# A gated recurrence with two dense layers: r and v loaded in head order, transposes in half rows, fewer output transfers

## The diff under test

- r and v are loaded with their heads in the order of the input, one transfer for each half of the partitions instead of two. The transposes of both then take one head of one half at a time (64x64), the second of each two as a product with the unit matrix.
- The transposes of w, a, b, dn and st work on 64 rows at a time and write the two banks of a pair. PSUM is four pairs instead of three pairs and two singles.
- `xT` is laid out as (chunk, batch, time), so y goes out in two transfers a group with 512 contiguous bytes instead of four with 256. The dense layers' x loads are cut in two, eight transfers instead of four.
- k loads move from ScalarE's queue to the sync queue; the product for k (`kn`) moves from GpSimd to VectorE; the copies `bk` move from VectorE to ScalarE.
- The tables of the order, `BANK`, `SOLVE_FROM` and `SOLVE_AT` are new.

```diff
@@ load_x
-        src = xT[rows, :].rearrange("d (b s) -> d b s", b=B)[:, :, bass.ds(n * C, C)]
-        sp.dma_start(x[parts, k, :].rearrange("p (b t) -> p b t", b=B), src).then_inc(loaded, 16)
+        for half in range(C // CH):
+            src = xT[rows, bass.ds(n * TOK + half * (B * CH), B * CH)]
+            dst = x[parts, k, :].rearrange("p (b c t) -> p b c t", b=B, t=CH)[:, :, half, :]
+            sp.dma_start(dst, src.rearrange("d (b t) -> d b t", b=B)).then_inc(loaded, 16)
@@ attention
-        pair = [ctx.enter_context(nc.psum_tensor(f"pair{i}", [P, 2, 512], F32)) for i in range(3)]
-        single = [ctx.enter_context(nc.psum_tensor(f"single{i}", [P, 1, 512], F32)) for i in range(2)]
+        pair = [ctx.enter_context(nc.psum_tensor(f"pair{i}", [P, 2, 512], F32)) for i in range(4)]
@@ the steady tables
             "PE": [("g", 0), ("p", 0), ("gs", 0), ("qt", 0), ("a", 9), ("w", 11), ("z", 0), ("dn", 10), ("ys", 0),
-                   ("k", 1), ("vz", 0), ("yt", 0), ("n", 9), ("st", -1), ("rr", 0), ("r", 2), ("b", 10), ("ak", 1),
-                   ("xy", 0)],
-            "SP": [("load v1", 1), ("load v0", 1), ("system", 8), ("load r0", 2), ("solved", 1), ("load r1", 2),
-                   ("dense", -1), ("unit", 8), ("y", -1), ("inverse", 1)],
+            "PE": [("g", 0), ("p", 0), ("gs", 0), ("qt", 0), ("a", 9), ("w", 11), ("z", 0), ("dn", 10), ("k", 1),
+                   ("ys", 0), ("vz", 0), ("yt", 0), ("n", 9), ("st", -1), ("rr", 0), ("ak", 1), ("r", 2), ("xy", 0),
+                   ("b", 10)],
+            "ACT": [("r", 1), ("load a0", 9), ("rates", 1), ("b", 9), ("p", 0), ("gs", 0), ("qt", 0), ("w", 11),
+                    ("z", 0), ("k", 1), ("load b1", 11), ("vz", 0), ("bk", 1), ("load w0", 12), ("load b0", 11),
+                    ("st", -1), ("dense", -1), ("inverse", 0), ("load a1", 10), ("load w1", 13)],
+            "DVE": [("ak", 0), ("inverse", 0), ("x", -1), ("y", -1), ("kn", 1), ("scan", 10), ("a", 9), ("dn", 10),
+                    ("dense", -1), ("n", 9), ("rr", 0), ("bn", 10)],
+            "SP": [("dense", -2), ("system", 8), ("load v1", 1), ("solved", 1), ("load k0", 2), ("load v0", 1),
+                   ("unit", 8), ("load r0", 2), ("y", -1), ("inverse", 1), ("load k1", 2), ("load r1", 3)],
...
-        SOLVE_FROM, SOLVE_AT = [3, 3, 5, 5, 5, 5, 8], 8
+        SOLVE_FROM, SOLVE_AT = [3, 6, 5, 5, 5, 7, 6], 11
-        BANK = {"g": 2, "p": 3, "qt": 3, "a": 1, "w": 4, "z": 0, "dn": 3, "ys": 1, "k": 2, "vz": 0, "n": 2, "st": 4,
-                "rr": 0, "r": 3, "b": 4, "ak": 2}
+        BANK = {"g": 2, "p": 3, "qt": 3, "a": 1, "w": 2, "z": 0, "dn": 3, "ys": 1, "k": 2, "vz": 0, "n": 2, "st": 3,
+                "rr": 0, "r": 3, "b": 0, "ak": 2, "fp": 2, "qf": 0}
@@ load
-                if n in ("r", "v"):
-                    for s in range(2):
-                        eng.dma_start(by_parity(n, g, j)[:, s], src.rearrange("(p s) t e -> s t p e", s=2)[s])\
-                            .then_inc(loaded[n][g % NATS[n]], 16)
-                else:
-                    eng.dma_start(natural(n, g)[rows(j)], src.rearrange("h t e -> t h e"))\
-                        .then_inc(loaded[n][g % NATS[n]], 16)
+                into = vz[g % NATS["v"]][:, 0, j, :, 0:D] if n == "v" else natural(n, g)
+                eng.dma_start(into[rows(j)], src.rearrange("h t e -> t h e"))\
+                    .then_inc(loaded[n][g % NATS[n]], 16)
@@ store, the output transfers of a group
-                for j in range(2):
-                    n0 = (2 * (g % 2) + j) * S + g // 2 * CH
-                    for s in range(2):
-                        dst = xT.rearrange("(p s e) n -> s e p n", s=2, e=D)[s, :, :, n0:n0 + CH]
-                        sp.dma_start(dst, yT[rows(s, D), j, :, :]).then_inc(y_stored, 16)
+                n0 = g // 2 * (B * CH) + g % 2 * (2 * CH)
+                for s in range(2):
+                    dst = xT.rearrange("(p s e) n -> s e p n", s=2, e=D)[s, :, :, n0:n0 + 2 * CH]
+                    sp.dma_start(dst, yT[rows(s, D), :, :, :].rearrange("e p j t -> e p (j t)")).then_inc(y_stored, 16)
@@ transposes on TensorE (w, a, b; st and dn likewise)
                 for p in range(HP):
-                    last = nc.tensor.transpose(ps[:, 0, p * P:(p + 1) * P], x[:, p, :, :].rearrange("t s e -> t (s e)"),
-                                               ident[:, :])
+                    for j in range(2):
+                        last = nc.tensor.transpose(ps[:, j, p * CH:(p + 1) * CH],
+                                                   x[rows(j), p, :, :].rearrange("t s e -> t (s e)"),
+                                                   ident[rows(j), rows(j)])
+            def turned(to, x, half, i):
+                unit = ident[rows(half), rows(half)]
+                return nc.tensor.matmul(to, x, unit, start=True, stop=True) if i else nc.tensor.transpose(to, x, unit)
+            def r_(g):
...
+                for m in range(HP):
+                    s, q = divmod(m, 2)
+                    for j in range(2):
+                        for i in range(2):
+                            last = turned(ps[rows(i), j, m * CH:(m + 1) * CH],
+                                          padded_nat["r"][g % NATS["r"]][rows(j), 2 * q + i, s, :], j, i)
@@ vz_ on TensorE
-                        src = vz[g % NATS["v"]][:, 0, j, s, 2 * q:2 * q + 2, :]
-                        last = nc.tensor.transpose(ps[:, j, m * P:(m + 1) * P], src.rearrange("t i e -> t (i e)"),
-                                                   ident[:, :])
+                        at = (j * HP + m) * CH
+                        for half in range(2):
+                            for i in range(2):
+                                h = 2 * (2 * q + i) + s
+                                last = turned(ps[rows(i), half, at:at + CH], vz[g % NATS["v"]][rows(half), 0, j, h, :],
+                                              half, i)
```

More of the change, by code:

```diff
@@ L68, in attention @@
         nat = {n: ring(f"nat_{n}", NATS[n], [P, DM]) for n in ("b", "k")}
-        vz = ring("vz", NATS["v"], [P, 2, 2, 2, HP, W])
+        vz = ring("vz", NATS["v"], [P, 2, 2, H, W])
         bn, aT, nT = ([early[:, i, at * TOK:(at + 1) * TOK].rearrange(parts, **sizes) for i in range(EARLY)]
@@ L86, in attention @@
         G = sb("G", [P, 2, HP, W])
-        yT = sb("yT", [P, 2, HP, CH])
+        yT = sb("yT", [P, HP, 2, CH])
         xsum = sb("xsum", [P, 2, HP, D])
@@ new lines, in attention @@
+            "DVE": [("ak", 0), ("inverse", 0), ("x", -1), ("y", -1), ("kn", 1), ("scan", 10), ("a", 9), ("dn", 10),
+                    ("dense", -1), ("n", 9), ("rr", 0), ("bn", 10)],
+            "POOL": [("step", 0), ("step", 0), ("step", 0), ("step", 0), ("stTc", -1), ("step", 0), ("step", 0),
+                     ("total", -2), ("step", 0), ("step", 0), ("step", 0)],
+            "SP": [("dense", -2), ("system", 8), ("load v1", 1), ("solved", 1), ("load k0", 2), ("load v0", 1),
+                   ("unit", 8), ("load r0", 2), ("y", -1), ("inverse", 1), ("load k1", 2), ("load r1", 3)],
@@ L119, in attention @@
         }
         FINISH = {
[2 rows of a table removed]
+            "PE": [("g", 0), ("r", 1), ("vz", -1), ("w", 3), ("b", 18), ("ys", -1), ("gs", 0), ("yt", -1), ("rr", -1),
+                   ("n", -3), ("p", 0), ("dn", -6), ("k", 1), ("qt", 0), ("a", 13), ("xy", -1), ("ak", 1), ("z", 0),
                    ("st", -1)],
[5 rows of a table removed]
-            "POOL": [("step", 0), ("step", 0), ("step", 0), ("step", 0), ("step", 0), ("step", 0), ("kn", 2),
-                     ("stTc", 10), ("step", 0), ("total", -1), ("step", 0), ("step", 0), ("step", 0), ("step", 0)],
@@ L131, in attention @@
-            "SP": [("load r0", 5), ("load r1", 4), ("solved", 4), ("unit", 13), ("load v0", 3), ("dense", 2),
-                   ("system", 5), ("load v1", 9), ("inverse", 8), ("y", 11)],
+            "ACT": [("r", 1), ("load a1", 2), ("load a0", -2), ("b", 14), ("gs", 0), ("load w0", 10), ("p", 0),
+                    ("w", 13), ("k", 1), ("bk", 0), ("qt", 0), ("inverse", 0), ("z", 0), ("load b0", 6), ("st", -1),
+                    ("load b1", 8), ("rates", 11), ("dense", 8), ("vz", 0), ("load w1", 8)],
@@ new lines, in attention @@
+            "DVE": [("ak", 0), ("inverse", 0), ("n", 13), ("kn", 4), ("dn", 0), ("a", 0), ("rr", -1), ("x", -1),
+                    ("y", -1), ("dense", 1), ("bn", 21), ("scan", 15)],
+            "POOL": [("total", -1), ("step", 0), ("step", 0), ("step", 0), ("step", 0), ("step", 0), ("step", 0),
+                     ("step", 0), ("step", 0), ("step", 0), ("stTc", 17), ("step", 0), ("step", 0)],
+            "SP": [("load k0", 7), ("dense", 11), ("solved", 5), ("system", 6), ("load r1", -1), ("load k1", 11),
+                   ("unit", 10), ("load r0", 3), ("load v1", 3), ("load v0", 13), ("inverse", 5), ("y", 15)],
@@ L133, in attention @@
         }
         START = {
[L135 to L138, removed]
```

(142 more changed lines are left out.)

4 lines of the change are left out of this document (removed), and 15 rows, old and new, of tables (FINISH, ORDER, START).

## The program it belongs to

```python
# r, k, v, w, a, b: (4, 8, 768, 40) = (batch, heads, time, head_dim), float32
for t in range(S):
    y[:, :, t] = einsum('bhd,bhde->bhe', r[t], state)
    Sa = einsum('bhde,bhe->bhd', state, a[t])
    state = state * w[t][..., None, :] - einsum('bhd,bhe->bhde', Sa, b[t])
    state = state + einsum('bhd,bhe->bhde', v[t], k[t])
x = y.transpose(0, 2, 1, 3).reshape(3072, 320)
h = x @ w_in                                  # 320 -> 2048
g = where(h >= 1, h, where(h <= -1, 0, (h + 1)**2 / 4))
x = g @ w_out                                 # 2048 -> 320
h = max(x @ w1, x @ w2, x @ w3)               # 320 -> 768
return h @ w_last                             # 768 -> 320
```

## Where the time went without the edit

| | before |
|---|---|
| median time | 1036.02 us |
| span of the profiled execution | 1034.5 us |
| TensorE busy | 953.1 us (92%), 12330 matmuls |
| VectorE, ScalarE, GpSimd busy | 512.3, 390.0, 450.6 us |
| last product of the first and of the last group (line 685) | begins at 101.4 and ends about 413 us |
| first dense matmul | 414.20 us |

### Its profile

How to read it: one execution, slowest core, us unless ns; L and a number is a source line. 1 busy time by engine, 2 the same in 40 slices (tenths; PEclk the granted TensorE clock), 3 DMA queues, 4 the chain that set the end, 5 groups by cost and what they waited for, 6 DMA issues and landing times.

```text
span 1034.5 us, 29780 instructions
## 1 busy us (share of the span) xinstructions
PE 953.1 (92%) x12330; PEld 803.8 (78%) x12330; DVE 512.3 (50%) x705; ACT 390.0 (38%) x719; POOL 450.6 (44%) x629
## 2 busy tenths in 40 slices
PE   5647999999988888998999999999999999999998
PEld 4536878888876677776888888888888888888887
DVE  7896776677643542895243324332433243234321
ACT  2114555555554554563233323331333133324321
POOL 4585595959587960332133123321332233123311
PEclk9886999999998999999999999999999999999999
DMA  6764667675645541561000100010001000100000
GB/s 103 117 115 69 137 104 146 104 142 100 135 85 114 113 83 29 170 182 39 1 27 1 31 1 26 0 30 0 25 0 30 0 25 0 30 0 26 1 0 26
DMA packets 242915, 61.27 MB, mean 59 GB/s; under 512 B 223728, under 2 KB 238832, under 8 KB 242800
## 3 DMA queue, kind: packets, MB, share of 16 engines
q1 hardware_dynamic: 147760, 44.86, 19.5%
q10 hardware_dynamic: 95040, 14.76, 8.8%
HBM read 44.89 MB, written 14.68 MB: 58 GB/s over the span
## 4 chain that ended last, share of the span: by engine, by line
PE 60%; SPq 17%; DVE 6%; issue 6%; POOL 4%; DMA 3%; ACT 2%; ACTq 2%; DVEq 0%; POOLq 0%
PE ring L1225 22%; PE acc L1225 17%; PE ring L1235 8%; SPq L266 8%; PE acc L1291 4%; PE ring L1267 3%; SPq L349 3%; SPq L304 2%; SPq L363 2%; POOL sysX L455 2%; ACTq L269 2%; POOL prod L451 1%; PE single L488 1%; PE pair L685 1%; DVE xsum L934 1%
## 5 line engine op out<-in xcount | busy, mean ns | idle before, releaser
L1413 POOL TENSOR_TENSOR hid_lo<-sq,hid_hi 128x512 fp32r<-128x512 f32 x132 | 173.9, 1318 | 444.3 <-ACT hid_hi L1352 444.3
L451 POOL TENSOR_TENSOR prod<-sysX 128x220 f32<-128x220 f32 (+14 forms) x191 | 98.2, 514 | 70.2 <-DMA sysX<-systems 51.1
L1464 DVE TENSOR_SCALAR clip<-ring 128x512 f32<-128x512 f32 x96 | 66.1, 689 | 116.8 <-PE ring L1235 113.9
L455 POOL TENSOR_TENSOR sysX<-sysX,prod 128x220 f32<-128x220 f32 (+14 forms) x191 | 111.9, 586 | 15.0
L1352 ACT CAST hid_hi<-sq 128x512 fp32r<-128x512 f32 x132 | 82.0, 621 | 95.4 <-DVE sq L1470 73.6
L1376 ACT ACTIVATE sq<-clip 128x512 f32<-128x512 f32 x96 | 60.7, 632 | 131.5 <-DVE clip L1464 129.7
L1470 DVE SCALAR_TENSOR_TENSOR sq<-clip,sq 128x512 f32<-128x512 f32 x96 | 70.7, 736 | 60.1 <-ACT sq L1376 60.1
L1495 DVE TENSOR_TENSOR sq<-ring,clip 128x512 f32<-128x512 f32 x36 | 24.9, 692 | 120.3 <-PE ring L1235 98.0
L1225 PE MATMUL acc<-hid_hi,wout_hi 128*128 128x512 f32 x192 | 75.9, 395 | 4.8 <-POOL hid_lo L1413 4.5
L1398 ACT COPY clip<-ring 128x512 f32<-128x512 f32 x36 | 21.2, 589 | 153.6 <-PE ring L1235 153.6
L1225 PE MATMUL ring<-x_hi,win_hi 128*128 128x512 f32 x192 | 75.0, 390 | 0.8 <-DVE settled L1567 0.8
(11 more groups left out here) (167 smaller groups left out, 2162.1 us busy)
## 6 DMA issues: line engine op xcount, KB each, us to landing
nat_r<-in_r_dram SPq DMA_DIRECT2D x96, 40.0 KB, 2.9
nat_k<-in_k_dram ACTq DMA_DIRECT2D x48, 80.0 KB, 3.1
vz<-in_v_dram SPq DMA_DIRECT2D x96, 40.0 KB
xT<-yT SPq DMA_DIRECT2D x96, 40.0 KB
out_dram<-res SPq DMA_DIRECT2D x24, 160.0 KB, 1.8
inverses_T<-sysX SPq DMA_DIRECT2D x7, 512.0 KB, 4.2
nat_w<-in_w_dram ACTq DMA_DIRECT2D x44, 80.0 KB
nat_a<-in_a_dram ACTq DMA_DIRECT2D x44, 80.0 KB, 3.3
```

Of the source, the lines that this page charges most:

```text
L451: g_.tensor_tensor(some, X[:, 0:j, j:j + 1].to_broadcast([P, j, rest]), X[:, j:j + 1, j + 1:BLK].to_broadcast([P, j, rest]), ALU.mult)\
L455: g_.tensor_tensor(X[:, 0:j, j + 1:BLK], X[:, 0:j, j + 1:BLK], some, ALU.add)\
L1413: nc.gpsimd.tensor_tensor(hid[at % HB][1][:, :], sq[at % 2][:, :], f32(hid[at % HB][0][:, :]), ALU.subtract)\
L1464: nc.vector.tensor_scalar(clip[f % 2][:, :], ring[(f + 2) % 4][:, :], -1.0, None, ALU.max).then_inc(clipped, 1)
```

## Measured

The kernel now needs 26.4% more time.

The changed kernel takes 1310.85 us, the median of four runs (1307.97 to 1317.38), against 1037.39 us for the kernel before on the same chip. The ratio is 1.2638 (95% interval 1.2582 to 1.2695): 273 us slower.

A forecast was written before the change was run, and what follows sets the result against it. TensorE and the sync queue were taken as the bounds; sixteen steady groups saving 1.2 to 1.6 us (19 to 26 us) plus about 3 us from the last groups gave about 1036 - 23, so 1013 us, range 997 to 1028.

The forecast's parts named there:

- What bounds the kernel before: Recurrence, about 100 to 340 us: steady 15 us a group, TensorE busy 48.02 of 50 us and sync queue nearly full.
- Half-row transposes: TensorE: eight take 0.46 us against 0.66 for four whole; w, a, b, st lose about 0.2 each; dn 0.92, not 1.09.
- r and vz: TensorE turning r and v: vz as 32 64x64 pieces 0.65 us instead of 1.09, r as sixteen 0.45 instead of 0.66.
- The strongest way to a slower result: Recurrence: r and vz cost double (+1.1 us a group), VectorE/ScalarE order adds 1 us; about 1047 us; slower by over 1% 0.07.
- The sync queue: Loads and stores per group: fewer v, r, y transfers, two more of k; 14 to some 11.5 us, no longer setting pace.
- Less TensorE work: Each steady group: TensorE work shrinks 1.2 to 1.6 us, and the group with it; TensorE sets the pace at about 13.7 us.

## Afterwards

### Why the prediction was wrong

**The main cause.** The kernel became 273 us slower because TensorE, in turning r and v, alternates between transposes, which span all 128 columns of its array, and 64x64 products, which span half of them. Every such change costs it time. (That a transpose which yields 64 columns also acts as one over all 128 is concluded from these runs.) With the same instructions in another order (all transposes of the stage, then all products) the kernel took 1064.74 us instead of 1310.85. What counts is the width, not the kind: with products alone, but wide and narrow ones in turn, it took 1490.69 us; with transposes and products in turn, both over all columns, 1079.59 us. For r the alternation costs 2.48 us over 14 more changes than the grouped order has, about 0.18 us each at a granted clock of 1.00. The Trainium skill has the rule in TensorEngine Tiling (Array Packing), Key Properties: changing the tiling mode, and not just the tile, drains TensorE. Under Restrictions, the same page of the Trainium skill says that column tiling switches off the transpose mode for fp32 input. That fits a transpose of 64 columns that acts as one of full width. The runs agree with both: small products alone step over the four corners of the array and take 1.16 us for 64 instructions; the alternating pieces take 7.97 us for 47; and transposes of 64 columns in turn with wide products take 2.45 us for 48.

**A second cost on top: the clock.** In 8 us in which vz alternated, 66 instructions began instead of 245, and the granted clock, at 1.00 just before, was 0.81, and 0.62 two stretches on. Between 100 and 300 us it was 0.72 to 0.85, against 0.97 to 1.00 with the same instructions grouped. Where it falls, other stages stretch: the last products of a group took 3.43 us at a mean of 0.56, close to the lower of the clock's two levels (1.2 GHz), instead of 1.97 at 1.00 (2.4 GHz). It is a consequence, since the reordering alone removed it. How the 246 us divide between waiting and clock was not measured apart.

**What bounds the kernel before: right in part.** TensorE and the sync queue were called nearly full, and both were: TensorE was busy 140.7 of 150 us, and between 120 and 350 us the queue waited for other engines only 0.6 us. But the pace of 15 us a group was that of the slower groups: the first sixteen distances (101 to 327 us) average 14.1 us, and all 23, with the shorter last ones, 13.5.

**Half-row transposes: right.** Those of w, a and b take 0.41 to 0.46 us for eight pieces, as forecast from k's, where four whole ones took 0.66. The sixteen of dn took about 0.7 us, less than the 0.92 forecast.

**r and vz: the step that failed.** 32 pieces of vz were priced at 0.65 us, because a row of 32 score products took that long. Two things went wrong. Those 32 were instructions, and a product in fp32 is two of them where a transpose is one; so vz is 48, not 32, and even with the kinds apart it takes about 1.7 us against 1.09 before, and r 1.02 against 0.66. And the model row held pieces of one shape, while the new stages mix two; measured, vz took 7.97 us and r 3.50, where 0.65 and 0.45 had been counted. These 10.4 us are most of the 11.6 us by which the distance of two groups grew.

**The strongest way to a slower result: right place, far too small.** It said that r and vz could cost twice what was counted, plus a microsecond of waiting, 1047 us in all. It looked at how many pieces overlap, not at what lies between two unlike ones.

**The sync queue: right, and worth little.** With the pieces of r and v made wide transposes, the queue waits for VectorE (33.6 us on the systems' stores between 120 and 350 us, where before it waited 0.3 us). It no longer sets the pace.

**Less TensorE work is not a shorter group.** The forecast took 1.2 to 1.6 us a group off the pace. With wide transposes in r and vz (two neighbouring heads at once, which mixes heads up in the results but leaves the work behind them as it is), all the saved TensorE work was there: busy 128.6 instead of 140.7 us between 150 and 300 us. The kernel took 1030.68 us, 6 us less than before and not 23. Its first group's last product came 6.4 us earlier (95.00 against 101.45 us), in the start, to which the forecast gave nothing. The distance of the groups was 13.3 us against 13.5 (13.8 against 14.1 over the first sixteen), and 4 of the 10 us by which the last product of the last group came earlier were lost before the recurrence ended (407.9 against 414.1 us). Much of the saved time came back as idle time: "issue", in which TensorE waited for nothing that the profile shows, was 12.2 instead of 3.4 us, and 4.2 us went by before the last products, waiting for VectorE. What issue idle time is stays open. It grew with the number of TensorE instructions in four kernels (3.4, 12.2, 16.8 and 29.4 us for 12330, 13186, 14338 and 14914), but two more with 14338 had 7.4 and 4.2 us, so the number alone does not explain it. The grouped order is 27 us slower than the kernel before; turning r and v in wide transposes instead took 34 us off it, so that loss lies in the pieces of r and v and not in the rest of the change. The new tables were not tried apart.

### What to carry to other kernels

Before cutting a stage into smaller TensorE pieces, write down for each one which rows and which columns of the array it takes, transposes of fp32 at full width, and keep pieces of one shape together; a loop over unlike pieces can often just be turned inside out. Price a new stage from a row of the profile with the same mix of shapes and the same count of instructions (fp32 products are two). When an engine is busy for 96% of a stretch, shortening its work shows only up to the next limit, so average the distance of many groups before the change, and look for what the engine will wait for after it.

### What was not expected of the hardware

- Changing between pieces over all columns and over 64 of them cost 0.13 to 0.18 us each time in r's stage, at a granted clock of 1.00. With the change half as often the kernel takes 1118.09 us instead of 1310.85; the loss shrinks by more than half.
- Alternating transposes and products is nearly free if both span all columns: 48 instructions in 2.45 us.
- 64 instructions of small products took 1.16 us, less than the 48 of transposes and products grouped (about 1.7 us): a product with the unit matrix, two instructions, was not dearer here than a small transpose.
- A stage in which TensorE is shown as 100% busy (8.00 of 8.00 us) can be one in which it gets little done; the count of instructions, 66 against 245, tells it.
